# Attention and two expert layers: empty rows on GpSimd, a narrower last transpose, and a re-timed lead

**Trace summary.** One profiled execution on the slowest core, in us unless ns is written; L12 is line 12 of the kernel. 1 busy time (PEld: TensorE's weight loads), 2 busy tenths in 40 slices (PEclk: granted clock), 3 DMA queues, 4 the chain that ended last, 5 costly groups with the idle time before them and its releaser, 6 DMA issues.

```text
span 1179.1 us, 17415 instructions
## 1 busy us (share of the span) xinstructions
PE 1090.3 (92%) x5776; PEld 957.2 (81%) x5776; DVE 822.3 (70%) x1591; ACT 781.7 (66%) x1370; POOL 686.2 (58%) x734
## 2 busy tenths in 40 slices
PE   4657888788999999999999999999999999999998
PEld 3656878787888877888888878888888888899998
DVE  5885788788586777685868787847687958335533
ACT  5675787678586866685768776847585857445542
POOL 3345676576666665666566656665554644455553
PEclk9787999899999999999999999999999999999999
DMA  4113444344443333434443434344333322433332
GB/s 136 59 60 94 120 142 124 98 121 132 139 121 107 117 107 97 115 112 131 119 122 100 124 100 130 110 142 117 104 96 96 86 72 75 129 110 107 108 108 76
DMA packets 76841, 128.55 MB, mean 109 GB/s; under 512 B 8656, under 2 KB 26064, under 8 KB 76752
## 3 DMA queue, kind: packets, MB, share of 16 engines
q1 hardware_dynamic: 76752, 127.44, 36.8%
HBM read 122.68 MB, written 4.72 MB: 108 GB/s over the span
## 4 chain that ended last, share of the span: by engine, by line
PE 76%; DVE 16%; ACT 4%; issue 3%; POOL 0%; DMA 0%; SPq 0%; ACTq 0%; DVEq 0%; POOLq 0%
PE bank L761 19%; PE bank L763 19%; PE bank L762 19%; PE scores L731 5%; PE turned L743 4%; PE pv L756 3%; PE pv L755 3%; DVE top L585 2%; DVE p_lo L615 2%; DVE g_lo L650 2%; DVE prob L597 2%; DVE edge L590 2%; DVE den L604 2%; DVE flat L610 1%; ACT prob L470 1%
## 5 line engine op out<-in xcount | busy, mean ns | idle before, releaser
L400 POOL TENSOR_TENSOR w_lo<-w_raw,w_hi 128x512 fp32r<-128x512 f32 x320 | 428.9, 1346 | 218.0 <-ACT w_hi L464 214.4
L761 PE MATMUL bank<-x_hi,w_hi 128*128 128x512 f32 (+2 forms) x640 | 244.1, 381 | 9.9 <-DVE x_lo L671 7.4
L761 PE MATMUL bank<-g_hi,w_hi 128*128 128x512 f32 (+2 forms) x640 | 242.2, 378 | 4.2 <-DVE g_lo L650 4.0
L763 PE MATMUL bank<-x_hi,w_lo 128*128 128x512 f32 (+2 forms) x640 | 239.4, 374 | 0.0
L762 PE MATMUL bank<-x_lo,w_hi 128*128 128x512 f32 (+2 forms) x640 | 239.2, 374 | 0.0
L763 PE MATMUL bank<-g_hi,w_lo 128*128 128x512 f32 (+2 forms) x640 | 237.8, 372 | 0.0
L762 PE MATMUL bank<-g_lo,w_hi 128*128 128x512 f32 (+2 forms) x640 | 237.2, 371 | 0.0
L464 ACT ACTIVATE w_hi<-w_raw 128x512 fp32r<-128x512 f32 x320 | 199.7, 626 | 46.0 <-PE bank L763 45.3
L485 ACT ACTIVATE p_hi<-turned 128x640 fp32r<-128x640 f32 x144 | 101.0, 701 | 88.4 <-PE turned L743 88.0
L585 DVE TENSOR_REDUCE top<-scores 128x1 f32<-128x576 f32 x134 | 101.1, 755 | 79.5 <-PE scores L731 78.7
L470 ACT ACTIVATE prob<-scores,edge 128x576 f32<-128x576 f32 x134 | 98.8, 738 | 81.8 <-DVE edge L590 81.0
(11 more groups left out here) (65 smaller groups left out, 1786.6 us busy)
## 6 DMA issues: line engine op xcount, KB each, us to landing
w_raw<-weights SPq DMA_DIRECT2D x320, 256.0 KB, 2.7
k_raw<-k_in SPq DMA_DIRECT2D x64, 288.0 KB, 2.8
v_raw<-v_in SPq DMA_DIRECT2D x64, 160.0 KB, 2.2
yT<-y_out SPq DMA_DIRECT2D x12, 256.0 KB, 3.2
q_raw<-q_in SPq DMA_DIRECT2D x16, 160.0 KB, 2.9
q_raw<-q_in SPq DMA_DIRECT2D x16, 128.0 KB, 2.8
q_raw<-q_in SPq DMA_DIRECT2D x8, 224.0 KB, 3.0
q_raw<-q_in SPq DMA_DIRECT2D x8, 192.0 KB, 2.9
```

Of the source, the lines that this page charges most:

```text
L400: nc.gpsimd.tensor_tensor(w_lo[:, slot], w_raw[:, slot], f32(w_hi[:, slot]), ALU.subtract).then_inc(w_lo_ready, 1)
L761: nc.tensor.matmul(out, w_hi[:, slot, i], moving_hi, start=first, stop=False)
L763: return nc.tensor.matmul(out, w_lo[:, slot, i], moving_hi, start=False, stop=last)
```

**Starting point.**

| what | value |
|---|---|
| median of three runs | 1176.69 us (1175.31 to 1181.11) |
| the profiled execution's own time / its span | 1180.94 us / 1179.1 us |
| busy share of the span: PE, DVE, ACT, POOL | 92%, 70%, 66%, 58% |
| PE busy in 20 to 100 us (four stretches of 20) | 12.91, 13.78, 12.14, 10.24 us |
| first expert matmul | 104.65 us, after a wait of 2.5 us for POOL w_lo L400 |
| PE busy in 160 to 200, 200 to 300 us | 32.66, 82.37 us |
| PE busy in 300 to 500, 500 to 700, 700 to 900 us | 193.93, 198.40, 199.10 us |
| PE busy in 1000 to 1179 us | 175.87 us |

**Computes.**

```python
scores = scale * np.matmul(q, k.transpose(0, 1, 3, 2))          # 4 batches, 8 heads, 576 x 576, head size 64
thresh = np.max(scores, axis=-1, keepdims=True) - tau
scores = np.where(scores >= thresh, scores, -1000000000.0)
scores = scores - np.max(scores, axis=-1, keepdims=True)
attn = np.exp(scores)
attn = attn / (np.sum(attn, axis=-1, keepdims=True) + 1e-09)
x = np.matmul(attn, v)                                          # then (2304 tokens) x 512
h = x @ w_in;  x = (h * np.clip(h + 3.0, 0.0, 6.0) / 6.0) @ w_out   # 512 -> 2048 -> 512
h = x @ w_in2; y = (np.maximum(h, 0.0) ** 2) @ w_out2
```

**Change tried.**

- Empty rows: the maximum-against-threshold comparison stays on GpSimd, which now makes flat itself (1/576 for an empty row, else 0) in one further operation, one tick earlier in its order. VectorE adds 1e-9 to the sum by an operation with one input instead of adding GpSimd's extra, and makes no flat.
- The last transpose takes the 64 remaining columns, not 128; the other 64 rows of its output are set to zero once. High and low halves of that chunk change places.
- The low parts of q and k of the first two heads are made on VectorE; the first q (and tau) are loaded from ScalarE's queue.
- The lead is 7 ticks longer than its tiles, not 10; within it and after, some work is moved by a tick or to another place in a tick.

```diff
-LEAD = HEAD_TILES + 10
+LEAD = HEAD_TILES + 7
-def later(series, lead, busy, odd=(0, 0)):
+def later(series, lead, busy, odd=(0, 0), apart=(0, 0)):
-        ticks.append(max([tick] + ticks[-1:]))
+        ticks.append(max(tick, ticks[-1] + choose(t, *apart)) if ticks else tick)
-TURN = later(NORM, 1, 1, (1, 2))
+TURN = later(NORM, 1, 1, (1, 2), (0, 1))
-VALUE = later_head([LOWER[FINAL_TILE[h]] for h in range(HEADS)], 1, 1)
+VALUE = later_head([LOWER[FINAL_TILE[h]] for h in range(HEADS)], 2, 1)
-ADD = later_head(CORR, 1, 0)
+ADD = later_head(CORR, 0, 0)
-SPLIT_V = [... choose(FINAL_TILE[h-2], 2, 0) ...]
+SPLIT_V = [... choose(FINAL_TILE[h-2], 3, 0) ...]
...
 # sync: loads in the order k0 k1 v0 v1; q0, tau, q1 from ScalarE's queue
-            for h in range(2):
-                load_qk(h)
-                load_v(h)
+            load_qk(0)
+            load_qk(1)
+            load_v(0)
+            load_v(1)
...
 # gpsimd, empty_rows(pair)
-                if pair >= 2:
-                    pool.wait_ge(flat_ready, pair - 1)
                 nc.gpsimd.tensor_tensor(above[:, cols], edge[:, cols, 1], top[:, cols],
                                         ALU.subtract).then_inc(above_ready, 1)
                 pool.wait_ge(above_ready, pair + 1)
-                nc.gpsimd.tensor_scalar(none_left[:, cols], above[:, cols], 0.0, None,
-                                        ALU.is_gt).then_inc(none_ready, 1)
-                pool.wait_ge(none_ready, pair + 1)
-                nc.gpsimd.tensor_scalar(extra[:, cols], none_left[:, cols], float(S), 1e-9, ALU.mult,
-                                        ALU.add).then_inc(extra_ready, 1)
+                if pair >= 2:
+                    pool.wait_ge(prob_ready, 2 * pair - 2)
+                nc.gpsimd.tensor_scalar(flat[:, cols], above[:, cols], 0.0, 1.0 / (S + 1e-9), ALU.is_gt,
+                                        ALU.mult).then_inc(flat_ready, 1)
             for tick in range(TICKS):
                 if tick < LEAD:
-                    for p in SHARE_AT[tick]:
-                        empty_rows(p)
-                    for h in SPLIT_QK_AT[tick]:
-                        lower_qk(h)
                     if tick == LEAD - 3:
                         for unit in range(3):
                             lower_unit(unit)
+                    for h in SPLIT_QK_AT[tick]:
+                        lower_qk(h)
                     for h in SPLIT_V_AT[tick]:
                         lower_v(h)
+                    for p in (SHARE_AT + [[]] * 1)[tick + 1]:
+                        empty_rows(p)
                 else:
-                    for p in SHARE_AT[tick]:
+                    for p in (SHARE_AT + [[]] * 1)[tick + 1]:
                         empty_rows(p)
...
 # scalar: normalise waits for both; the order within a tick
                 act.wait_ge(flat_ready, t // 2 + 1)
+                act.wait_ge(rinv_ready, t // 2 + 1)
 # lead: correction, the first three weight units, upper_qk, upper_v, ... (were upper_qk, correction, upper_v,
 #   upper_prob, weight units)
 # busy: gate, upper_qk, upper_y, exponent, upper_x, correction, upper_unit, upper_v, normalise, ... (were upper_y,
 #   gate, upper_qk, exponent, correction, upper_x, upper_unit, normalise, upper_v, ...)
...
 # vector
+            nc.vector.memset(turned[REM:P, 0:P], 0.0).then_inc(consts, 1)
             def row_maximum(t):
                 dve.wait_ge(scores_ready, t + 1)
+                if t >= PROBS:
+                    dve.wait_ge(above_ready, t // 2 - 1)
             def shares(pair):
                 dve.wait_ge(masked, 2 * pair + 2)
-                dve.wait_ge(extra_ready, pair + 1)
-                nc.vector.tensor_tensor(den[:, cols], total[:, cols], extra[:, cols], ALU.add).then_inc(den_ready, 1)
+                nc.vector.tensor_scalar(den[:, cols], total[:, cols], 1e-9, None, ALU.add).then_inc(den_ready, 1)
                 dve.wait_ge(den_ready, pair + 1)
                 if pair >= 2:
                     dve.wait_ge(prob_ready, 2 * pair - 2)
                 nc.vector.reciprocal(rinv[:, cols], den[:, cols]).then_inc(rinv_ready, 1)
-                dve.wait_ge(rinv_ready, pair + 1)
-                nc.vector.tensor_tensor(flat[:, cols], rinv[:, cols], none_left[:, cols],
-                                        ALU.mult).then_inc(flat_ready, 1)
+            def first_head(h):
+                rows = q_st[h][D:P, q_slots(h)]
+                dve.wait_ge(k_hi_ready, h + 1)
+                nc.vector.tensor_tensor(k_lo[:, h], k_raw[h][:], f32(k_hi[:, h]), ALU.subtract).then_inc(first_lo, 1)
+                dve.wait_ge(q_hi_ready, h + 1)
+                nc.vector.tensor_tensor(rows, q_raw[h][D:P, 0:JOBS[0].length], f32(rows),
+                                        ALU.subtract).then_inc(first_lo, 1)
 # busy: lower_x now ahead of add_halves
...
 # tensor
-                nc.tensor.transpose(turned[:, 0:P], source[:, S - P:S], ident[:])
+                nc.tensor.transpose(turned[0:REM, 0:P], source[:, FULL * P:S], ident[:])
 # lead: the product with v now ahead of the transposes
```

More of the change, by code:

```diff
@@ L30 @@
 SCALE = 1.0 / 8.0
-SPAN = 448
+SPAN = 512
 BLOCKS = (320, 512, 512, 512, 448)
@@ L61 @@
 HEADS = 2 * len(JOBS)
-assert max(job.length for job in JOBS) == SPAN
+assert max(job.length + job.length % P for job in JOBS) <= SPAN
 def tiles_of(job, x):
@@ L128 @@
 SPLIT_QK = [0 if h < 2 else SCORE[FINAL_TILE[h - 2]] + choose(FINAL_TILE[h-2], 1, 0) for h in range(HEADS)]
-SPLIT_V = [2 if h < 2 else VALUE[h - 2] + choose(FINAL_TILE[h-2], 2, 0) for h in range(HEADS)]
+SPLIT_V = [2 if h < 2 else VALUE[h - 2] + choose(FINAL_TILE[h-2], 3, 0) for h in range(HEADS)]
 def at_ticks(series):
@@ L202, in build @@
         above = sb("above", [P, PROBS])
-        none_left = sb("none_left", [P, PROBS])
-        extra = sb("extra", [P, PROBS])
         den = sb("den", [P, PROBS])
@@ L240, in build @@
         k_lo_ready = sem("k_lo_ready")
+        first_lo = sem("first_lo")
         v_lo_ready = sem("v_lo_ready")
@@ L247, in build @@
         above_ready = sem("above_ready")
-        none_ready = sem("none_ready")
-        extra_ready = sem("extra_ready")
         den_ready = sem("den_ready")
@@ L286, in q_slots @@
             job = JOBS[h // 2]
[L287 to L291, removed]
+            first = SPAN - job.length if h % 2 == 0 else REM
             return slice(first, first + job.length)
@@ L298, in tile_columns @@
                 return slice(SPAN - REM, SPAN + REM) if x == 0 else slice(0, P)
-            first = q_slots(h).start + tile.part * P if x == 0 else P + tile.part * P
+            first = q_slots(h).start + tile.part * P + (REM if x == 1 and JOBS[tile.job].length % P else 0)
             return slice(first, first + P)
@@ L318, in _ @@
         def _(sp):
-            sp.dma_start(tau_in[:], tau.partition_broadcast(P)).then_inc(tau_loaded, 16)
             def load_qk(h):
@@ L323, in load_qk @@
                 if h >= 2:
-                    sp.wait_ge(k_lo_ready, h - 1)
-                    sp.wait_ge(q_lo_ready, h - 1)
+                    if h < 4:
+                        sp.wait_ge(first_lo, 2 * (h - 2) + 2)
+                    else:
+                        sp.wait_ge(k_lo_ready, h - 3)
+                        sp.wait_ge(q_lo_ready, h - 3)
                 sp.dma_start(k_raw[x][:], k_in[job.batch, 2 * job.pair + x]).then_inc(k_loaded[x], 16)
-                sp.dma_start(q_raw[x][:, 0:job.length],
-                             q_in[h, :, 0:job.length]).then_inc(q_loaded[x], 16)
+                if h >= 2:
+                    sp.dma_start(q_raw[x][:, 0:job.length],
+                                 q_in[h, :, 0:job.length]).then_inc(q_loaded[x], 16)
             def load_v(h):
@@ L379, in lower_qk @@
             def lower_qk(h):
+                if h < 2:
+                    return
                 x = h % 2
@@ L385, in lower_qk @@
                 pool.wait_ge(q_hi_ready, h + 1)
-                pool.wait_ge(k_lo_ready, h + 1)
+                pool.wait_ge(k_lo_ready, h - 1)
                 nc.gpsimd.tensor_tensor(rows, q_raw[x][D:P, 0:JOBS[h // 2].length], f32(rows),
                                         ALU.subtract).then_inc(q_lo_ready, 1)
-                pool.wait_ge(q_lo_ready, h + 1)
+                pool.wait_ge(q_lo_ready, h - 1)
             def lower_v(h):
@@ L519, in upper_y @@
                                      ACT.Copy).then_inc(x2_hi_ready, 1)
-            act.wait_ge(consts, 7)
+            for h in range(2):
+                act.dma_start(q_raw[h][:, 0:JOBS[0].length], q_in[h, :, 0:JOBS[0].length]).then_inc(q_loaded[h], 16)
+                if h == 0:
+                    act.dma_start(tau_in[:], tau.partition_broadcast(P)).then_inc(tau_loaded, 16)
+            act.wait_ge(consts, 8)
             nc.scalar.activation(act_t[:, 0, 0:1], half_col[:], ACT.Exp)
@@ L524, in _ @@
                 if tick < LEAD:
+                    for h in CORR_AT[tick]:
```

(53 more changed lines are left out.)

**Predicted.** After about 130 us TensorE was taken to bound the kernel, with gains left in the first block's attention and TensorE's waits up to 300 us. Sum: 1177 - 10 (lead) - 5 (after it) = 1162 us, range 1149 to 1175.

**Outcome.** The edit hardly moved the run time (+0.3%).

The changed kernel takes 1182.26 us (median of 20 runs, 1178.08 to 1187.81), the kernel before 1178.74 us in its 20; the ratio is 1.003 (95% interval 1.0018 to 1.0042). It is 0.3% slower. The profiled execution took 1179.26 us (span 1177.5), 3 us under its kernel's median, and that of before 1180.94 us, 2 us over; so in these two traces the changed kernel is the faster one by 1.7 us, and the loss of 3.5 us shows only in the medians. Sizes are taken from medians where there are any.

The account below looks back on a forecast made before the run.

Parts of the forecast that it names:

- with the place one tick earlier I count 3 us: Lead: GpSimd came to its empty rows 4.2 us late and the chain waited; one tick earlier wins 3 us.
- The way to a slower kernel: GpSimd waits for the next tick's threshold, transposes a tick apart: TensorE's 22.5 us waits double, 1189 us; slower had 0.07.
- within 0.5%: Whole kernel: the measured time stays within 0.5% of the kernel before; chance 0.15.
- the lead's 14 us: Lead: the gains counted there came to 14 us, of which 10 were kept because some turns into waits for ScalarE.
- the 5 us after it: After the lead: 5 us back from TensorE's 22.5 us of waits for the last low part of the probabilities.
- den no longer waits for GpSimd's third operation: Lead: den, 619 ns for two columns on VectorE, is freed of that wait, counted as 2 us.
- The start: Kernel start: k's low part takes about half of GpSimd's 1.41 us on VectorE; with q's part, 1 us won.
- The weights' parts: First expert matmul: parts made before other work save most of the 2.5 us that it waited.
- The 64-column transpose: Last transpose: it still streams 128 columns and gives nothing.

**Why the prediction was wrong.**

It foresaw 1162 us and a gain of 1.3%; 1182.26 us came, 0.3% slower. Its sum is nearly what one part of the change, the shares (flat made on GpSimd, den from one input), gave alone: 1162.95 us. That is partly luck, since the sum also counted parts that gave nothing. Another part, which it took for a small gain, took the gain back.

- **Main cause.** The loss comes from the empty rows' new place on GpSimd, one tick early and ahead of everything else in the tick. With only that undone after the lead, the changed kernel took 1169.51 us in place of 1182.26; with only that added to the kernel in which nothing but the shares were changed, the time went from 1162.95 to 1176.88 us. GpSimd then stands until the next tick's threshold (48.9 us in the first block, against 1.3) and, let go by it, works off its queue just when VectorE comes to den. VectorE's two-column den then lasts until GpSimd's operation ends: 941 ns against 448 in the first block; in the whole kernel 65 of the 72 dens begin inside a long GpSimd operation, against 52. That makes VectorE late with the low parts of the probabilities, and TensorE waits for them: 11.2 us from 130 to 1000 us with the shares alone, 21.2 with the early place added; 24.1 us in the changed kernel, 11.9 with the early place undone. Without den (the reciprocal taken of the sum itself) they are 12.4 us and the changed kernel took 1156.46 us, although GpSimd still stood for 35.8 us in the first block; so what the early place adds to these waits passes through den. GpSimd's own late results held TensorE's matmuls for only 1.6 us after the lead. In the traces of the changed kernel and of the one with the early place undone, 4.3 us of the difference lie in the first block and 8.4 behind it; how much of it is den's was not measured in time.
- **The step that failed** was "with the place one tick earlier I count 3 us": a gain in the lead, and nothing put down for the same place after the lead, where it cost 12.75 us (13.9 us on the shares alone). The gain of 3 us was a misreading of the 4.22 us before GpSimd's comparison, which the view calls "issue". The timeline of before shows GpSimd idle there, not late: it starts 0.14 us after VectorE's second threshold ends (35.25 us).

```profile
35.03 0.22 DVE L590 SCALAR_TENSOR_TENSOR edge<-coef,top,shift 128x2 f32<-128x2 f32 x1
...
35.39 0.20 POOL L409 TENSOR_TENSOR above<-edge,top 128x2 f32<-128x2 f32 x1 [4.23 <-issue]
```

  An earlier place in the order of an engine whose operations wait for a producer isn't an earlier start: the wait holds all that stands behind it, and the producer then sets the moment of that work.
- **The way to a slower kernel** (GpSimd waits for the next tick's threshold, TensorE's waits of 22.5 us double, 1189 us; chance of a slower kernel 0.07) had more right than its chance. The waits did double, but from the 11.2 us to which the shares bring them, and so came to 24.1 us, near where they began; the result, 0.3% slower, lies in the "within 0.5%" that had 0.15. That the way leads through den was not seen, though it could be read: in the trace of before den took from 0.16 to 1.24 us for two columns, and each of its 49 calls above 0.21 us ended within 0.06 us of the end of a GpSimd operation.
- **The shares were right.** Taking flat from VectorE and changing den was counted at 8 of the lead's 14 us and at the 5 us after it; with the shares alone the kernel took 1162.95 us, 1.34% less than before. The split was off: 10 us were foreseen in the lead and 5 after it; the lead gave 5.8 us (first expert matmul at 98.85 against 104.65 us) and the first block another 10.4 (from there to the second block's first expert matmul 205.1 us against 215.5). In that block of 320 columns TensorE waits for VectorE, and two small operations, den of 0.60 and flat of 0.67 us, became one of 0.44; over 130 to 1000 us TensorE's waits for the low parts fell by 11.3 us, where 5 were counted.
- **"den no longer waits for GpSimd's third operation", counted as 2 us:** the long time wasn't a wait for that result, as it stays when the result is no longer used. den with one input has 497 ns in the lead against 619, and over the whole kernel 569 ns against 538.
- **The start, counted as 1 us, cost 0.5:** the first score matmul came at 8.83 us in place of 8.37. The faster low parts were real (0.76 us for k in place of 1.41), but tau, now behind q on ScalarE's queue, landed at 6.31 us and held ScalarE's first split.
- **The weights' parts, counted as most of 2.5 us:** that wait is gone from the changed kernel, but its first expert matmul comes no earlier (98.90 us) than with the shares alone (98.85), where a wait of 2.6 us for them still stands before it. What the lead won is thus no more than what the shares alone win there.
- **The other orders give the rest of the loss**, for the greater part by one of them. From the shares with early GpSimd (ratio 0.9982) to the whole change (1.003) are 0.48%. Moving the high part of the first layer's result back ahead of the split of k and q won 4.35 us (1177.91 against 1182.26 us): behind that split, in the one trace there is, TensorE stood for 1.91 us at the start of a second layer and then worked at a mean granted clock of 0.57 of full speed for 8 us. Moved alone in the kernel before, the same order cost nothing (ratio 0.9999), so it seems to hurt only where VectorE is late already. What the remaining moves cost one by one, the transposes held a tick apart among them, was not tried.

The 64-column transpose was foreseen to give nothing. It wasn't run alone; its median is 270 ns in both traces.

**What to carry to other kernels.**

When small operations of VectorE have means far above their shortest (den: 168 ns at least, 1436 at most), look at what GpSimd runs at their ends before counting them as fixed cost; removing such an operation is worth more than its width says, and replacing it by one with fewer inputs less. Before a waiting operation is moved ahead in an in-order queue, ask which event will then release the work behind it, and what the other engines do just after that event. A change of several parts whose sum moves the time little is worth splitting: here one part alone gave 1.34%, and the rest took all of it back.

**What the runs showed of the hardware.**

The long operations are a matter of kind. Those of VectorE that read two tensors in SBUF (edge, the low parts of g and of x: 677 ns or 1421 for the same 128x512 x_lo) and den with its single input vary with what GpSimd does. In the changed kernel's trace all 50 dens and all 33 edges that took clearly more than their shortest time ended within 0.06 us of the end of a GpSimd operation; the long low parts of g and x end about 0.55 us after one, which is near their own 0.68 us. Operations with an operand in PSUM don't vary so (the low parts of the probabilities 682 to 688 ns on the mean, the mask 814 to 818, in every kernel), and the reciprocal takes 165 to 170 ns in all of them, also when it starts inside a GpSimd operation.

The Trainium skill, "SBUF — State Buffer", section "SBUF: two separate sides", says that VectorE and GpSimd share a pair of ports, held by one for a whole instruction, and that on VectorE's side operations with two SBUF inputs or in a mode that uses both ports take part. The trace agrees: den, begun at 244.73 us inside GpSimd's w_lo, ended 0.02 us after it. That den is in such a mode with one input no run here shows by itself; its times (168 to 1436 ns) are as that section would have them.
